# Output scatters that GpSimd no longer waits for, earlier gathers of known blocks, and state-token steps spread out

**Profiler page.** The page is one execution under the profiler, slowest core; times in us unless marked ns, Lnnn a source line. Parts: engine busy times, 40 slices in busy tenths (PEclk is TensorE's granted clock), DMA queues, the critical chain, the costliest instruction groups (busy, mean ns, idle before and its releaser), DMA issues.

```text
span 1180.4 us, 19474 instructions
## 1 busy us (share of the span) xinstructions
PE 1135.7 (96%) x7245; PEld 907.5 (77%) x7246; DVE 599.4 (51%) x1115; ACT 431.0 (37%) x803; POOL 479.0 (41%) x563
## 2 busy tenths in 40 slices
PE   8999999999999999999999899699889799999997
PEld 4677777777777777777778898598688688888887
DVE  3475756647557566475564686322724525225221
ACT  2344324334343243343442454222724524125221
POOL 1442214133142141332454756444545445445444
PEclk8999999999999999999999899799999899999999
DMA  7554423523434244223423336511722715111111
GB/s 254 191 190 151 125 92 129 160 83 118 133 135 125 92 137 152 72 85 110 163 72 108 120 115 213 184 38 53 248 98 97 260 44 178 44 49 49 40 49 39
DMA packets 62278, 141.54 MB, mean 120 GB/s; under 512 B 9248, under 2 KB 29600, under 8 KB 55136
## 3 DMA queue, kind: packets, MB, share of 16 engines
q1 hardware_dynamic: 51120, 118.22, 30.2%
q0 software_dynamic: 11088, 22.35, 6.0%
HBM read 122.67 MB, written 19.13 MB: 120 GB/s over the span
## 4 chain that ended last, share of the span: by engine, by line
PE 83%; DMA 5%; POOL 5%; issue 4%; DVE 2%; POOLq 1%; ACT 0%; DVEq 0%; SPq 0%; ACTq 0%
PE bank L1356 26%; PE bank L1358 24%; PE bank L1357 24%; PE bank L1387 5%; DMA out<-y_sb,scatter_cur 2%; POOL xg L648 2%; DMA xg<-x_rows,gather_cur 2%; PE bank L1413 1%; DVE weights L1155 1%; PE bank L1400 1%; PE bank L1351 1%; DMA xt_in<-x_t 1%; DMA xg<-x_rows,gather_early 1%; POOL slot_rows L565 1%; POOL slot_x L558 0%
## 5 line engine op out<-in xcount | busy, mean ns | idle before, releaser
L601 POOL TENSOR_TENSOR glo<-g_sb,ghi 128x512 fp32r<-128x512 f32 (+1 forms) x108 | 134.6, 1246 | 404.4 <-ACT ghi L688 403.9
L1356 PE MATMUL bank<-ghi,w_out 128*128 128x512 f32 (+1 forms) x432 | 173.3, 401 | 3.1 <-POOL glo L601 3.1
L1358 PE MATMUL bank<-ghi,w_out 128*128 128x512 f32 (+1 forms) x432 | 164.7, 381 | 0.0
L1357 PE MATMUL bank<-glo,w_out 128*128 128x512 f32 (+1 forms) x432 | 163.5, 379 | 0.0
L648 POOL DMA_INDIRECT xg<-x_rows,gather_cur x140 | 139.7, 998 | 52.0 <-issue 50.1
L1356 PE MATMUL bank<-aT_hi,state_w 128*128 128x512 f32 x384 | 152.7, 398 | 1.0 <-DVE aT_lo L992 1.0
L1357 PE MATMUL bank<-aT_lo,state_w 128*128 128x512 f32 x384 | 149.6, 390 | 0.0
L1358 PE MATMUL bank<-aT_hi,state_w 128*128 128x512 f32 x384 | 149.6, 389 | 0.0
L1192 DVE TENSOR_TENSOR g_sb<-bank,a_sb 128x512 f32<-128x512 f32 (+1 forms) x108 | 70.9, 656 | 145.6 <-PE bank L1358 117.7
L688 ACT ACTIVATE a_sb<-bank 128x512 f32<-128x512 f32 (+1 forms) x108 | 61.9, 573 | 201.1 <-PE bank L1358 201.1
L1356 PE MATMUL bank<-weights,ht_hi 128*128 128x512 f32 x296 | 119.2, 403 | 13.2 <-DVE ht_lo L1284 12.9
(11 more groups left out here) (197 smaller groups left out, 2135.1 us busy)
## 6 DMA issues: line engine op xcount, KB each, us to landing
w_ring<-w_ab SPq DMA_DIRECT2D x48, 1024.0 KB, 4.9
raw<-w SPq DMA_DIRECT2D x30, 1024.0 KB, 5.7
xn_in<-x_n SPq DMA_DIRECT2D x16, 512.0 KB, 3.5
x_rows<-y_sb SPq DMA_DIRECT2D x32, 256.0 KB
xt_in<-x_t SPq DMA_DIRECT2D x7, 1024.0 KB, 4.9
w_raw<-w_ab SPq DMA_DIRECT2D x8, 512.0 KB, 6.0
w_out_raw<-w_o POOLq DMA_DIRECT2D x12, 256.0 KB, 4.9
xg<-x_rows,gather_cur POOLq DMA_INDIRECT x140
```

Of the source, the lines that this page charges most:

```text
L601: pool.tensor_tensor(glo[:, f % 2, 0:cols], g_sb[:, 0:cols], ghi[:, f % 2, 0:cols].bitcast(F32), ALU.subtract).then_inc(g_split, 1)
L1356: T.matmul(acc, hi_s, hi_m, start=start, stop=False)
L1357: T.matmul(acc, hi_s, lo_m, start=False, stop=False)
L1358: return T.matmul(acc, lo_s, hi_m, start=False, stop=stop)
```

**Starting point.**

| what | value |
|---|---|
| median of 3 runs | 1180.69 us (1180.38 to 1185.3) |
| profiled execution, its own time | 1182.28 us |
| profiled execution, span | 1180.4 us |
| TensorE (PE) busy | 1135.7 us, 96% of the span |
| VectorE (DVE) / ScalarE (ACT) / POOL busy | 599.4 / 431.0 / 479.0 us |
| chain that ended last, by engine | PE 83%, DMA 5%, POOL 5%, issue 4%, DVE 2% |
| gathers of `gather_x` | 140 indirect DMAs, 998 ns of POOL each |

**Computes.**

```python
def reference(x, state, w_a, w_b, w_out, w_gate, w_output_gate, w1, w2):
    # 8 batches, 8 heads of 64, 512 rows of x and 32 rows of state each
    s = 0.125 * x @ state.T;  xread = softmax(s) @ state
    t = 0.125 * state @ x.T;  sread = softmax(t) @ x
    y = concat([xread, sread], axis=2)          # as 4352 rows of 512
    y = ((y @ w_a) * (y @ w_b)) @ w_out         # 512 -> 1536 -> 512, every row
    # 8 experts of 512 -> 1024 -> 512; every row goes to one expert
    e = argmax(y @ w_gate)
    g = softmax(y @ w_gate)[e] * sigmoid(y @ w_output_gate)[e]
    return g * (relu(y @ w1[e]) @ w2[e])
```

**Patch.** POOL's loop no longer waits for the landing of the output scatter: `free_y` and the semaphore `y_free` are gone, and ScalarE waits for `y_scattered` itself, in `finish`, before it writes `y_sb`. `gather_known(2)` is issued ahead of the last table scatters, `gather_known(3)` ahead of the last `scatter_x`, and the first output scatter comes between `scatter_x(8)` and `scatter_rows(8)`; VectorE turns block 2 before it computes the places of the last rows, and block 3 before the loop of experts. For that, `xg` and `y_sb` have other places in SBUF. In b = 8 the eight gathers of the early blocks are spread over more steps, and the second early block is turned one step later. The gate matmuls of b = 7 and b = 8 are divided into parts that are done as their inputs arrive. The block counter is lower by one in ScalarE's and POOL's code, which changes the constants.

```diff
@@ -46,7 +46,8 @@
 
 W1_PIECES = ((0, 1, 2), (3, 4), (5, 6, 7))
 W2_PIECES = {8: (0, 1), 9: (2, 3, 4), 10: (5, 6, 7)}
-TURN_EARLY = (6, 8)
+TURN_EARLY = (6, 9)
+LG_PART = (4, 5, 7)
 LOW_LATE = {8: (10, 11)}
 OUT_LATE = {7: (8, 9), 8: (10,), 9: (11,)}
 W2_LOW = {9: (0, 1, 2), 10: (3,), 11: (4, 5)}
@@ -66,7 +67,8 @@
         c[:, C_ROW + t] = t // 4 * (S + NS) + t % 4 * P + p
     c[:, C_MIN:C_FIRST] = 1
     c[:, C_MIN] = EARLY + 1
-    c[:, C_FIRST] = EARLY
+    c[:, C_FIRST:C_LAST] = -1
+    c[:, C_FIRST] = EARLY - 1
     for m in range(2):
         c[:, C_LAST + m] = 4 * (B * S + m * P + p)
     c[:, C_PART:C_END] = (p // NS)[:, None]
@@ -157,12 +159,12 @@
         xs_lo = sb("xs_lo", [P, KT, 2, P], F32R, offset=start["glo"])
         hs = sb("hs", [P, 2, 512], F32, offset=start["a_sb"])
         raw1 = sb("raw1", [P, KT, FF], F32, offset=start["xt_in"])
-        y_sb = sb("y_sb", [P, DM], F32, offset=start["spare4"])
-        xg = sb("xg", [P, DM], F32, offset=start["spare4"] + DM * 4)
+        xg = sb("xg", [P, DM], F32, offset=start["spare4"])
         xr = sb("xr", [P, DM], F32, offset=start["sread"])
         xid = sb("x_rows", [P, 4, E * COLS], F32, offset=start["sread"] + DM * 4)
         meta = sb("meta", [P, E * COLS, 2], F32, offset=start["sread"] + DM * 4 + 16 * E * COLS)
-        assert 4 * (DM + 4 * E * COLS) >= 4 * G8 * KT and 24 * E * COLS + 4 * DM <= 12288
+        y_sb = sb("y_sb", [P, DM], F32, offset=start["sread"] + DM * 4 + 24 * E * COLS)
+        assert 24 * E * COLS + 4 * DM >= 8192 and 24 * E * COLS + 8 * DM <= 12288
         jcmp = sb("jcmp", [P, E, TILES], F32, offset=start["y1r"])
         tab = sb("tab", [1, BLOCKS], F32, offset=start["y1r"] + 1088)
         m88 = sb("m88", [P, E, E], F32, offset=start["y1r"] + 1632)
@@ -312,6 +314,8 @@
             if 12 * b + f in SW_AT:
                 n, c = SW_AT[12 * b + f]
                 before += [("SW", n, c, q) for q in range(2)]
+            if b == 8 and f in LG_PART:
+                between.append(("LGP", 7, LG_PART.index(f), 0))
             if b and f == 8:
                 between.append(("LG", b - 1, 0, 0))
             if b and f == 10:
@@ -585,7 +590,6 @@
                 pool.wait_ge(early_meta_loaded, 16)
                 pool.tensor_copy(sidx[:, 0:KNOWN], meta_e[:, :, 0].bitcast(I32))
                 pool.tensor_copy(scales[:, 0:KNOWN], meta_e[:, :, 1]).then_inc(meta_done, KNOWN)
-                pool.sem_inc(y_free, 1)
 
             for f in range(3):
                 load_wo(f)
@@ -607,11 +611,15 @@
                         scatter_rows(b - 2)
                     if b == 8 and f == 2:
                         early_rows()
-                        for t in range(4):
+                        for t in range(2):
                             gather_early(0, t)
+                    if b == 8 and f in (3, 4):
+                        gather_early(0, f - 1)
                     if b == 8 and f == 7:
-                        for t in range(4):
+                        for t in range(3):
                             gather_early(1, t)
+                    if b == 8 and f == 8:
+                        gather_early(1, 3)
                     if b == 8 and f == 9:
                         early_meta()
                     if b == 0 and f + 1 < FT:
@@ -622,62 +630,57 @@
             def gather_known(k):
 
                 pool.wait_ge(b_done, 9 * FT)
-                pool.wait_ge(xr_done, k)
-                pool.sem_inc(rows_seen, 1)
+                wait(pool, x_gathered, 64 * (k - EARLY))
+                wait(pool, xr_done, k)
                 for t in range(4):
                     pool.indirect_dma_start(xg[:, t * P:(t + 1) * P], None, x1[0:4 * 7 * S, :], bass.IndirectOffsetOnAxis(
                         ap=gcur_e[:, t, k:k + 1], axis=0)).then_inc(x_gathered, 16)
 
+            last_row = pool.to_reg(ROWS - 1)
+
+            def scatter_y(k):
+
+                pool.wait_ge(meta_done, k)
+                pool.wait_ge(y_evac, k)
+                pool.tensor_copy(scur[:, :], sidx[:, bass.ds(column(k - 1), 1)]).then_inc(scur_set, 1)
+                pool.wait_ge(scur_set, k)
+                pool.sem_inc(rows_seen, 1)
+                pool.indirect_dma_start(out, bass.IndirectOffsetOnAxis(ap=scur[:, 0:1], axis=0), y_sb[:, :], None,
+                                        bounds_check=last_row, oob_is_err=False).then_inc(y_scattered, 16)
+
+            gather_known(EARLY)
             scatter_rows(7)
-            gather_known(EARLY)
+            gather_known(EARLY + 1)
             scatter_x(8)
+            scatter_y(1)
             scatter_rows(8)
 
-            def gather_x(k):
-
+            def gather_x(q):
+
+                k = q + 2
                 at_ = pool.value_load(bcol[0:1, bass.ds(column(k), 1)], min_val=0, max_val=E * COLS - 1)
-                wait(pool, x_gathered, 64 * (k - EARLY))
+                wait(pool, x_gathered, q * 64)
                 pool.tensor_tensor(gcur[:, :].unsqueeze(2), xid[:, :, bass.ds(at_, 1)].bitcast(I32), part[:, :].unsqueeze(2),
                                    ALU.add).then_inc(gcur_set, 1)
                 pool.tensor_copy(sidx[:, bass.ds(column(k), 1)], meta[:, bass.ds(at_, 1), 0].bitcast(I32))
                 pool.tensor_copy(scales[:, bass.ds(column(k), 1)], meta[:, bass.ds(at_, 1), 1]).then_inc(meta_done, 1)
-                pool.wait_ge(gcur_set, k - KNOWN + 2)
+                pool.wait_ge(gcur_set, q)
                 wait(pool, xr_done, k)
                 pool.sem_inc(rows_seen, 1)
                 for t in range(4):
                     pool.indirect_dma_start(xg[:, t * P:(t + 1) * P], None, x1, bass.IndirectOffsetOnAxis(
                         ap=gcur[:, t:t + 1], axis=0)).then_inc(x_gathered, 16)
 
-            def scatter_y(k):
-
-                pool.wait_ge(meta_done, k)
-                pool.tensor_copy(scur[:, :], sidx[:, bass.ds(column(k - 1), 1)]).then_inc(scur_set, 1)
-                pool.wait_ge(scur_set, k)
-                pool.wait_ge(y_evac, k)
-                pool.sem_inc(rows_seen, 1)
-                pool.indirect_dma_start(out, bass.IndirectOffsetOnAxis(ap=scur[:, 0:1], axis=0), y_sb[:, :], None,
-                                        bounds_check=last_row, oob_is_err=False).then_inc(y_scattered, 16)
-
-            def free_y(k):
-
-                pool.wait_ge(y_scattered, k * 16)
-                pool.sem_inc(y_free, 1)
-
-            last_row = pool.to_reg(ROWS - 1)
-            for k in range(1, EARLY):
-                scatter_y(k)
-                free_y(k)
-            gather_known(EARLY + 1)
             pool.wait_ge(y_stored, 36 * 16)
             pool.wait_ge(tables_ready, 1)
             pool.wait_ge(xid_loaded, 4 * 16)
             pool.wait_ge(meta_loaded, 16)
             pool.wait_ge(counts_ready, 1)
-            blocks = pool.value_load(counts[0:1, 3 * E:3 * E + 1], min_val=E + EARLY, max_val=BLOCKS - 2)
-            with pool.Fori(EARLY, blocks) as k:
-                gather_x(k + 2)
-                scatter_y(k)
-                free_y(k)
+            last = pool.value_load(counts[0:1, 3 * E:3 * E + 1], min_val=E + EARLY - 1, max_val=BLOCKS - 3)
+            blocks = last + 1
+            with pool.Fori(EARLY, blocks) as q:
+                gather_x(q)
+                scatter_y(q)
             scatter_y(blocks)
             pool.wait_ge(y_scattered, blocks * 16)
             pool.wait_ge(x_gathered, blocks * 64)
@@ -868,29 +871,31 @@
                 copy(xs_hi[:, :, place, :].rearrange("p c (t r) -> p c t r", t=4),
                      xr[:, :].rearrange("p (t c r) -> p c t r", t=4, c=KT)).then_inc(xshi_done, 1)
 
-            def finish(k, y=0, early=None):
-
+            def finish(m, y=0, early=None):
+
+                k = m + 1
                 act.wait_ge(ye_done, k)
-                act.wait_ge(y_free, k)
+                if early == 0:
+                    act.wait_ge(y_stored, 36 * 16)
+                else:
+                    act.wait_ge(y_scattered, m * 16)
                 act.wait_ge(meta_done, k)
                 bank = Y[y] if early is None else PS[4 + early]
                 nc.scalar.activation(y_sb[:, :], bank[:, :], ACT.Copy, scale=scales[:, bass.ds(column(k - 1), 1)]).then_inc(y_evac, 1)
 
-            def body(k, e=None, par=0, prev=True):
-
+            def body(m, e=None, par=0, prev=True):
+
+                k = m + 1
                 w1, w2 = (range(8), range(8)) if e is not None else ((), ())
                 for n in w1[:W1_EARLY]:
                     w1_hi(n, par, e)
-                if not prev:
-                    finish(k, early=1)
                 relu(0, k)
                 for n in w1[W1_EARLY:7]:
                     w1_hi(n, par, e)
                 ht(0, k)
                 for n in w1[7:]:
                     w1_hi(n, par, e)
-                if prev:
-                    finish(k)
+                finish(m, early=None if prev else 1)
                 for n in w2[:W2_EARLY]:
```

(91 more changed lines are left out.)

**Forecast.** TensorE, busy in 96% of the span, was taken to bound the kernel, so only idle time and slow clock could return: -18 - 2.5 - 3 + 3, about -20.5 us, giving 1160 us, between 1149 and 1172 us.

**After the run.** Change in run time: -1.5%.

The changed kernel took 1165.07 us (median of 7 runs, 1163.09 to 1166.58). Taken together with it, the kernel before took 1183.71 us (8 runs, 1180.38 to 1186.37). The ratio is 0.9845, with a 95% interval of 0.9828 to 0.9863: 1.55% faster. The profiled execution has a span of 1162.4 us, against 1180.4 us before.

The account below looks back on a forecast made before the run.

Parts of the forecast that it names:

- 18 for the wait of GpSimd: At TensorE's long stops on gathers: without free_y, 5 of 7.35 us return per stop, two thirds, so 18 of 27.5 us.
- 2.5 for spread gathers: At TensorE's wait for a GpSimd subtraction held up by early gathers: spreading them returns 2.5 of the 3.1 us.
- 3 for the clock: Behind TensorE's long stops, where the granted clock is low: about 3 us return, estimated from 4.4 us in one window.
- a loss of 3 for a later table: Output scatter ahead of the last table scatters: table load and first unknown block's gather come some 3 us later.

**Why the prediction was right, and which of its terms were not.**

**The forecast.** It said 1160 us, between 1149 and 1172 us; 1165.07 us were measured, at a ratio of 0.9845 (0.9828 to 0.9863). Direction and mechanism held. Of the 5 us between forecast and measurement, 3.0 us are the kernel before itself, which took 1180.69 us in the runs that the forecast started from and 1183.71 us beside the changed kernel. Four terms made up the forecast gain of 20.5 us: 18 for the wait of GpSimd, 2.5 for spread gathers, 3 for the clock, and a loss of 3 for a later table.

**The main cause.** GpSimd no longer sits out the landing of each output scatter. Before, it stood idle at this point for 113.3 us in 33 blocks from 760 us on, in the landing and the 1.2 us of loop instructions behind it, and that time stood between the gathers that feed TensorE. With the wait taken away alone, the kernel before took 1160.77 us, a ratio of 0.9810; with the wait alone put back into the changed kernel, that took 1183.54 us, a ratio of 1.0003. One part carries the whole gain. ScalarE, which has the wait now, waited 0.99 and 1.5 us for a scatter in the expert stage; for its other results there it waited only for TensorE.

**The sum, part by part.** The removed wait alone took 22.6 us off, where the forecast had 18 and, for the clock behind the stops, 3. Spread early gathers and the divided gate on top of it added 0.4 us (1161.2 against 1160.77 us, within the spread of the runs), where the forecast had -2.5. The earlier gathers of the known blocks, with what was moved along with them, then added 3.9 us, where the forecast had +3. That makes -18.3 us, and -18.6 us were measured. The total came closer than its parts: the wait, with what it does to the clock, was worth 1.6 us more than reckoned, the spread gathers 2.9 us less. That they partly offset each other is luck.

**The 18 us for this wait.** It was reckoned as two thirds of every stop, 18 of 27.5 us. With the wait taken away alone, TensorE's waits on VectorE fell by 15.6 us, to 11.9 us; in the changed kernel they fell by 13.6 us, to 13.9 us. The weak step was to treat all stops alike. The stops at the first expert had 8.02, 3.33 and 0.34 us, 11.7 us together, and those behind it 27.5 - 11.7 = 15.8 us. Of these, 13.9 - 1.9 - 0.15 - 1.0 - 7.5 = 3.3 us are left in the changed kernel, so four fifths went. The removed wait alone brought the stops at the first expert to 8.8 us (0.50, 1.87 and 6.47), and TensorE went on behind them at 753.54 in place of 758.50 us. In the changed kernel they have 10.6 us (1.89, 0.15, 1.04 and 7.53) and end at 756.06 us: the rest of the change gave half of these 5.0 us back.

**The 3 us for the later table.** The loss was real, but how it came about was read wrongly. The load of the table of rows began at 737.50 us, against 732.24 us before, and the first gather of a block not known beforehand was to be later with it. It was not: it started at 745.74 us, against 746.99 us before, where it had waited for the gather of block 3, which itself had stood behind a landing. The loss shows only beside the kernel with the removed wait alone, where the load began at 731.85 us and this gather started at 741.19 us, 4.6 us before that of the changed kernel.

The prediction put the late table down to the output scatter ahead of the last table scatters; with those two exchanged the kernel took 1165.52 us, no less. What did it was the new placement of the known blocks: with their gathers and turns in their old places, and ScalarE's first steps with them, the load began at 731.03 us and the kernel took 1161.2 us, 3.9 us less. The trace shows two ways. The gather of block 2 pushes the table scatters of b = 7 back (from 712.84 to 717.88 us), and VectorE, which must overwrite their source for b = 8, stood 4.4 us until 726.14 us. And the gather of block 3 stands ahead of the last scatters in GpSimd's queue. Other buffers for b = 8 took the 4.4 us away but left the queue, and returned only 1.9 us. The two ways were not run apart otherwise.

**The 2.5 us for spread gathers.** TensorE's wait for `glo`, the low part that GpSimd makes by a subtraction and that the early gathers had held up, fell from 3.1 to 0.6 us, as forecast. The prediction passed over the divided gate beside it, whose first piece stands in TensorE's order ahead of its input: 2.04 us of wait. With the gate of b = 7 in one piece that wait was 0.86 us, one of 1.00 us came at 705.36 us, and the kernel took 1163.88 us, 1.2 us less, which is within the spread of the runs. Spread gathers and divided gate cancel almost fully; the last `glo` of the first stage starts at 705.32 us, against 705.99 us before.

**The 3 us for the clock.** From the end of the first expert's stops (758.50 and 756.06 us) to the end, the kernel gained 15.6 us. TensorE's idle time there fell from 23.6 to 12.4 us. Its busy time, for the same 2288 matmuls, fell from 398.3 to 394.0 us, which is 4.3 us. The granted clock of this stretch was 0.98 before and is 0.99 now; it stood at 0.89 and 0.91 in the windows from 920 and 980 us before and at 1.00 in both now. So the term had about the right size, if the shorter busy time is put down to the clock. No run changed the clock by itself.

**What to carry to other kernels.**

Let the engine whose buffer is at stake wait for a store's landing, and not the engine that issues the next loads; here the issuing engine lost a wait of 113 us ahead of its gathers, and the one that took it over waited 2.5 us. Look at what that engine does next all the same: in one order of its work here, ScalarE stood 2.8 us and TensorE 3.0 us behind it. Before moving a transfer up in the order of a queue, look at what it overtakes: here an early gather of data that was not urgent held up small scatters whose source had to be overwritten and whose table the next stage began with. When several edits of one change go the same way, run the strongest alone, since the rest may cost time that it hides: here 4.3 of 22.6 us.

**What the runs showed of the hardware.**

GpSimd's index addition on 128x4 elements took 2.69 us in the changed kernel and 4.07 us with the last table scatters put ahead of the first output scatter, where it takes 0.18 to 0.23 us in 30 of the 34 other blocks of either kernel and at most 0.71 us in the rest. This is the changed kernel's:

```profile
742.21 2.69 POOL L663 TENSOR_TENSOR gather_cur<-x_rows,part 128x4 int32<-128x4 int32 x1 [6.43 <-issue]
```

In both cases VectorE ran subtractions of two SBUF operands without a gap, and the addition ended (at 744.90 and 745.50 us) as the last of them did, `xs_lo` (at 744.85 and 745.45 us). The `ht_lo` that followed reads one operand from PSUM and did not hold it. The Trainium skill, SBUF — State Buffer, section "Who interferes with whom", says that a VectorE instruction with two SBUF inputs contends with a GpSimd instruction that reads SBUF, that the ports they share are an exclusive lock, and that the order of issue decides who blocks. The trace agrees, and adds that a row of five to seven such instructions held a short GpSimd operation until the row ended. It need not: with GpSimd's wait for the landing removed alone, the addition at 738.77 us took 0.47 us and ended at 739.24 us, while the second of two such subtractions, begun at 739.11 us, ran on until 739.79 us. What makes the difference is not shown. In the kernel with other table buffers for b = 8, the addition at 742.52 us fell where VectorE stood idle (741.54 to 750.69 us) and took 0.19 us. No run removed the VectorE work and left all else.

A scatter or gather costs GpSimd about 1 us (1017 ns mean for the changed kernel's gathers) while landings take 3.2 to 5.7 us in the rows of this document. The Trainium skill, Perfetto Trace Analysis, section "DMA Instruction — SWDGE (GPSIMD)", says that the profiled interval ends when the last descriptor is written and not when the data have moved. The rows agree: GpSimd's rows for the scatters last about 1 us, and the landing is seen only in who waits for it.
